# The low part of a split product, formed by an adding DMA in place of a GpSimd subtraction

### What does this kernel compute?

```python
# attention: a decayed linear recurrence over t, y[t] = q[t] . S_re[t]
# B, H, S, D = 4, 8, 768, 48; its 3072 tokens of 384 features are x
def _moe_ref(x, w_gate, w_val, w_out, rms_g):       # first network, d_ff 1536
    rms = np.sqrt(np.mean(x * x, axis=-1, keepdims=True) + 1e-06)
    xn = x / rms * rms_g
    g = xn @ w_gate
    silu = g * (1.0 / (1.0 + np.exp(-g)))
    val = xn @ w_val
    return (silu * val @ w_out).astype(np.float32)

def _moe2_ref(x, w_in, w_out):                      # second network, d_ff 2048
    h = x @ w_in
    g = np.maximum(h, 0.0) + np.log1p(np.exp(-np.abs(h)))
    return (g @ w_out).astype(np.float32)
```

### What was edited?

The low part of the first network's gated product is now formed in two pieces. ScalarE writes the negative of the high part to `pl`, and GpSimd's queue then issues a DMA that adds `hid` onto it. The next Silu into the same `hid` buffer, and the output product, wait for that DMA; its semaphore is split in two, by buffer. The first tile's two spilled output products, which worked on zeroed buffers, are left out, and with them the clearing of `pl`. GpSimd's loop over tiles is written out. The second network keeps its GpSimd subtraction.

```diff
             def lo(T, f):
-                pool.wait_ge(hi_done, F1 * T + f + 3)
-                pool.tensor_tensor(pl[:, f % 2, :], hid[:, f % 2, :], ph[:, f % 2, :].bitcast(F32),
-                                   ALU.subtract).then_inc(lo_done, 1)
+                pool.wait_ge(neg_done, F1 * T + f + 1)
+                pool.dma_start(pl[:, f % 2, :], hid[:, f % 2, :], accum_op=ALU.add).then_inc(lo_done[f % 2], 16)
...
             def silu(T, f):
                 act.wait_ge(gv_done, 2 * (F1 * T + f) + 1)
-                act.wait_ge(lo_done, F1 * T + f + 1)
+                need(act, lo_done[f % 2], 8 * F1 * T + 16 * (f // 2))
...
+            def neg(T, f):
+                act.wait_ge(hi_done, F1 * T + f + 3)
+                act.activation(pl[:, f % 2, :], ph[:, f % 2, :].bitcast(F32), ACT.Copy, scale=-1.0).then_inc(neg_done, 1)
...  (ScalarE's step: neg(3i) stands right behind hi(3i); neg(3i+1) behind y_copy(m, 0); neg(3i+2) behind xh_of)
-            dve.memset(pl[:, 0, :].bitcast(F32), 0.0).then_inc(lo_done, 1)
-            dve.memset(pl[:, 1, :].bitcast(F32), 0.0).then_inc(lo_done, 1)
...
             def out_of(T, f, first, final):
                 pe.wait_ge(hi_done, F1 * T + f + 3)
-                pe.wait_ge(lo_done, F1 * T + f + 3)
+                pe.wait_ge(lo_done[f % 2], 8 * F1 * T + 16 * (f // 2 + 1))
...
             def out_block(T, f):
+                if T == 0 and f < 2:
+                    return
                 if f < 2:
                     spill(T, f)
...
             for m in range(NJ):
-                pe.matmul(ybank[m][:, :], slab[:, 0, 0:P], ph[:, 0, :], start=True, stop=False)
+                last = pe.matmul(ybank[m][:, :], slab[:, 0, 0:P], ph[:, 0, :], start=True, stop=True)
+            last.then_inc(out_done, 2)
```

More of the change, by code:

```diff
@@ L233, in program @@
         gv_done, silu_done, p_done = sem("gv_done"), sem("silu_done"), sem("p_done")
-        hi_done, lo_done, out_done = sem("hi_done"), sem("lo_done"), sem("out_done")
+        hi_done, neg_done, lo_done, out_done = sem("hi_done"), sem("neg_done"), [sem(f"lo_done{i}") for i in range(2)], sem("out_done")
         y_act, y_dve, y_stored = sem("y_act"), sem("y_dve"), sem("y_stored")
@@ L549, in _ @@
                 w1_lo(f)
-            with pool.Fori(0, NT - 1) as T:
-                tile(T)
-            tile(NT - 1, last=True)
+            for T in range(NT):
+                tile(T, last=T == NT - 1)
             def lo2(T, f):
@@ L724, in step @@
                     hi(T, 3 * i)
+                    neg(T, 3 * i)
                 if last and i:
@@ L749, in step @@
                     y_copy(m, 0)
+                if T is not None:
+                    neg(T, 3 * i + 1)
                 if T is not None and i == 0:
@@ L761, in step @@
                     xh_of(x, par, col, T)
+                if T is not None:
+                    neg(T, 3 * i + 2)
                 if m is not None:
@@ L800, in exp_of @@
                 if isinstance(T, int) and T == 0 and f < 2:
-                    act.wait_ge(lo_done, F1 * NT + f + 1)
+                    act.wait_ge(lo_done[f % 2], 8 * F1 * NT)
                 else:
@@ L1555, in spill @@
                 pe.wait_ge(hi_done, F1 * T + i + 1)
-                pe.wait_ge(lo_done, F1 * T + i + 1)
+                pe.wait_ge(lo_done[i], 8 * F1 * T)
                 for m in range(NJ):
```

### What does the profiler show before the change?

How to read it: one execution, slowest core, us unless ns; L and a number is a source line. 1 busy time by engine, 2 the same in 40 slices (tenths; PEclk the granted TensorE clock), 3 DMA queues, 4 the chain that set the end, 5 groups by cost and what they waited for, 6 DMA issues and landing times.

```text
span 1173.4 us, 17259 instructions
## 1 busy us (share of the span) xinstructions
PE 1074.7 (92%) x5495; PEld 913.2 (78%) x5495; DVE 701.8 (60%) x2227; ACT 679.3 (58%) x1217; POOL 290.2 (25%) x260
## 2 busy tenths in 40 slices
PE   0456689999999999999999999989999999999997
PEld 0456678888888888888888878878888888888886
DVE  7798959999999999999999211212221313122211
ACT  5566646555555565665554333466666667676664
POOL 2211211111111111111111116733333333333332
PEclk9999999999999999999999999989999999999999
DMA  4988853433343443334332303320100101010000
GB/s 114 208 206 216 189 128 88 115 89 88 89 137 100 106 132 107 88 88 116 88 89 75 101 1 122 119 70 1 52 3 1 55 0 54 0 54 0 27 1 28
DMA packets 69051, 98.15 MB, mean 84 GB/s; under 512 B 5232, under 2 KB 58864, under 8 KB 68976
## 3 DMA queue, kind: packets, MB, share of 16 engines
q1 hardware_dynamic: 63792, 90.15, 27.0%
q0 software_dynamic: 5184, 7.08, 3.9%
HBM read 67.97 MB, written 29.24 MB: 83 GB/s over the span
## 4 chain that ended last, share of the span: by engine, by line
PE 34%; issue 26%; DVE 11%; DMA 11%; POOL 10%; ACT 6%; SPq 1%; POOLq 0%; DVEq 0%; ACTq 0%
PE gbank L1488 16%; POOL pl L556 10%; PE ybank L1488 10%; DMA rows_scratch<-pk 5%; DMA mm<-rows_scratch 4%; DVE prep L882 3%; PE sbank L1505 2%; DVE pk L882 2%; PE xbank L1517 2%; PE xbank L1516 1%; PE xbank L1520 1%; ACT L730 1%; PE xbank L1496 1%; DMA ytile<-in_w 1%; DVE state L1066 1%
## 5 line engine op out<-in xcount | busy, mean ns | idle before, releaser
L1488 PE MATMUL gbank<-xh,slab 128*128 128x512 f32 x1296 | 404.3, 393 | 1.5 <-ACT xh L641 1.5
L1488 PE MATMUL ybank<-ph,slab 128*128 128x512 f32 x1020 | 319.6, 395 | 4.8 <-ACT ytile L678 3.9
L1488 PEld LDWEIGHTS gbank<-xh,slab 128*128 128x128 f32 x1296 | 241.5, 189 | 50.2 <-ACT xh L641 1.7
L1488 PE MATMUL gbank<-xl,slab 128*128 128x512 f32 x648 | 253.3, 391 | 0.0
L1488 PEld LDWEIGHTS ybank<-ph,slab 128*128 128x128 f32 x1020 | 189.3, 189 | 42.9 <-issue 5.6
L531 POOL TENSOR_TENSOR pl<-hid,ph 128x512 fp32r<-128x512 f32 x72 | 99.7, 1384 | 461.4 <-ACT ph L671 461.4
L1488 PE MATMUL ybank<-pl,slab 128*128 128x512 f32 x510 | 199.6, 391 | 0.0
L556 POOL TENSOR_TENSOR pl<-hid,ph 128x512 fp32r<-128x512 f32 x96 | 125.6, 1309 | 268.0 <-ACT ph L817 268.0
L1368 DVE SCALAR_TENSOR_TENSOR hid<-gbank,hid 128x512 f32<-128x512 f32 x72 | 49.7, 691 | 214.4 <-ACT hid L808 214.4
L1488 PEld LDWEIGHTS gbank<-xl,slab 128*128 128x128 f32 x648 | 122.0, 188 | 26.2
L1488 PEld LDWEIGHTS ybank<-pl,slab 128*128 128x128 f32 x510 | 96.2, 189 | 20.8
(11 more groups left out here) (155 smaller groups left out, 1604.0 us busy)
## 6 DMA issues: line engine op xcount, KB each, us to landing
rows_scratch<-pk SPq DMA_DIRECT2D x24, 771.0 KB, 4.9
mm<-rows_scratch SPq DMA_DIRECT2D x96, 192.8 KB, 4.5
a_in<-in_a SPq DMA_DIRECT2D x24, 384.0 KB, 4.9
kq_in<-in_kq SPq DMA_DIRECT2D x24, 384.0 KB, 5.9
ytile<-in_w SPq DMA_DIRECT2D x36, 192.0 KB, 4.7
slab<-in_w POOLq DMA_DIRECT2D x36, 192.0 KB, 5.7
prep<-in_w SPq DMA_DIRECT2D x32, 192.0 KB, 2.5
y_scratch<-ytile SPq DMA_DIRECT2D x7, 768.0 KB, 5.4
```

The source lines that it names most:

```text
L1488: last = pe.matmul(out, slab[:, slot + part, cols], x, start=f, stop=l)
```

### How fast was the old version?

| | |
|---|---|
| time, median of 3 runs | 1174.3 us (1172.87 to 1177.24) |
| profiled execution: its time, its span | 1175.1 us, 1173.4 us |
| PE (TensorE) busy | 1074.7 us, 92% |
| DVE (VectorE) busy | 701.8 us, 60% |
| ACT (ScalarE) busy | 679.3 us, 58% |
| POOL (GpSimd) busy | 290.2 us, 25% |
| chain that ended last | PE 34%, issue 26%, DVE 11%, DMA 11%, POOL 10%, ACT 6% |

### Did it help?

New time over old: 0.9954, so close to no change.

The changed kernel takes 1169.9 us (median of 16 runs, 1166.1 to 1172.3) against 1175.7 us for the kernel before beside it (16 runs, 1172.9 to 1179.8). The ratio is 0.9954, 95% interval 0.9944 to 0.9964: about 5.4 us faster. The profiled execution took 1171.4 us, with a span of 1169.7 us.

The account below looks back on a forecast made before the run. TensorE was taken to bound the kernel where the change acts. The terms -4.1 - 2.5 + 3 + 2 gave about -2 us; leaning a little further down, the forecast was 1171 us, range 1162 to 1184.

Parts of the forecast that it names:

- Two output products removed: At the start, leaving out two output blocks on zeros was to save 2 x 2.07 = 4.1 us of TensorE.
- VectorE's relief: Attention stretch: without GpSimd's subtractions VectorE is freed some 3 us a step; TensorE gets back 1 to 4 us in all.
- The reload's contention: Attention stretch: the reload of rows shares DMA engines with the new traffic, adding 1 to 3 us.
- The adding DMA's landing: Each block's 256 KB adding DMA was estimated to take 6 to 8 us, the low part landing at 10 to 12.
- My 12.5 us until the low part is wanted: Output blocks: a low part is wanted 12.5 us after its value block ends, so the DMA lands just in time.
- the strongest way to the other side: Adding DMAs land in 10 us, each of 72 blocks waits about 0.5 us: some 1200 us; slower by over 0.5%: 0.23.
- The turn to the second network: There the gap is only 8.3 us, so TensorE should wait 2 to 4 us once.

### Why was the prediction right, and where its terms were not?

I had forecast 1171 us with a range of 1162 to 1184 us, some 3 us below the 1174.3 us known then, and 1169.9 us were measured, 0.46% or 5 to 6 us faster than before. Direction and size hold. Of the four terms of the sum, though, one had the wrong sign, one was too small, one did not show, and the one for the turn to the second network was about 1 us in place of 3.

The main cause of the measured gain is that GpSimd no longer runs an elementwise instruction on SBUF operands beside VectorE. With the two products on zeros kept, the negation and the adding DMA in place of the subtraction took the kernel from 1174.7 to 1166.9 us (ratio 0.9933). With the products left out on both sides the same trade is worth the ratios 1.0037 and 0.9954. With hardly any low-part work on GpSimd (32 of 512 columns) and no DMA the kernel took 1164.9 us (0.9925). And the change with GpSimd adding the two tensors itself, its negation and waits untouched, took 1182.9 us.

- **Two output products removed, -4.1 us: the wrong sign.** I took TensorE's blocks as its bound everywhere. In the first step of the first network it is not: VectorE has a step of attention work and is late for the masks. The kernel before with only the products left out took 1178.4 us, about 4 us more; the change with the products kept 1166.9 us, some 3 us less. TensorE waits 2.56 us for the masks in the changed kernel, and behind that wait its granted clock is 0.50 from 171 to 181 us, the lower of its two levels (1.2 against 2.4 GHz), which makes 0.80 on average over the 26 us from 170 us on. The Trainium skill, page "TensorE: Matmul & The Clock Gate", Part 1, says that the clock is halved by default and that activity releases it; by that rule, the trace agrees: it fell after an idle wait and rose again while TensorE was at work (busy 9.5 of the 10 us from 171 us on). The products on zeros did useful work of another kind: they filled TensorE's time until VectorE had caught up.
- **VectorE's relief, -1 to -4 us, 2.5 in the sum: too small.** The mechanism was right, a VectorE instruction standing still beside GpSimd's subtraction (1.45 us in place of 0.35). With the products kept the adding DMA takes the whole kernel down by 0.67%, 7.9 us, and the stretch from the first network's start to the last attention transposes by 6 to 9 us. The step that failed is the one from VectorE's hold to TensorE's time: I called TensorE's waits for state and reload small, and by the profile's list they are (6.4 us). Counted from start to start, TensorE's transposes of rows began 9.6 us late in sum in the kernel before and 2.0 us late with the adding DMA and the products kept, so most of the gain stands in front of them. VectorE was busy 86 of 90 us in the attention stretch, and it was the engine behind: it waited 0.5 us for reloaded rows before and 10.5 us in the changed kernel.
- **The reload's contention, +1 to +3 us: not seen.** Store and reload of rows have medians of 5.4 and 4.4 us on the page, where they had 4.9 and 4.5. With only 32 of 512 columns subtracted, so without the DMA's traffic or the negation, the kernel took 1164.9 us, against 1166.9 us with them, and the intervals of the two ratios (0.9925 and 0.9933) overlap. It would have come with more traffic: 192 KB more per block put 8 to 10 us on.
- **The adding DMA's landing, 6 to 8 us: right for one block in three.** It took 0.85 us on GpSimd and 3.4 us more in the median, 4.2 us in all. But in the attention stretch every third one lands in 6.3 to 8.1 us, as the one issued at 435.03 us, within the reload of rows at 433.72, in 7.9 us. TensorE waited for none of these. My 12.5 us until the low part is wanted left out the attention's matmuls between the blocks: measured from the value block's end it is 18 us in the median, and 12.5 us only behind the attention. So the strongest way to the other side, a wait of each block, did not come: TensorE waited for the adding DMA only twice, 2.2 us in all.
- **The turn to the second network, +2 to +4 us: right in kind, and about 1 us in size.** Of the two waits for the adding DMA, 2.2 us together, one lies at the turn (1.2 us) and the other earlier in the last tile (1.0 us). The wait for ScalarE's copy of `ybank`, the last output bank, right behind the turn fell from 3.9 to 2.6 us, so the stretch behind attention grew by 1.1 us only. When the last tile was reordered so that the two waits went, the copy's wait was 5.3 us and the kernel took 1171.2 us. The turn is set by ScalarE, which waits for the last block of the second network's weights before its table load: with that block's copies moved behind the copy of `ybank`, the kernel before took 1166.9 us and had no such wait. I had not looked for what ends last there.

A term of the wrong sign, one too small, one too large and one that did not show came out near the right sum: that the forecast was right is in large part luck. The change is two opposed ones. The adding DMA alone is worth 0.67%, and leaving out the products takes about 0.2% of the time back (0.4% in the kernel before).

The best version found keeps the adding DMA and the products, issues the last tile's negation and DMA first, and handles the last block of weights behind the copy of `ybank`. It took 1159.7 us, ratio 0.9873 to the kernel before.

### What carries over to other kernels?

Before work is taken off the bounding engine, look at whether the engine that feeds it is ahead at that place. If it is not, the work turns into a wait, and what stands behind the wait can cost more than the work did: here 4.1 us of matmuls were saved, and a 2.6 us wait with ten us at half the clock came in their place. An elementwise GpSimd instruction with SBUF operands is not off the path just because GpSimd is idle three quarters of the time: compare the same VectorE instruction with and without it alongside, and if VectorE is nearly full, an adding DMA onto a negative that ScalarE writes is a cheap way out, as long as the low part is wanted some ten us later. A list of waits by idle time understates many short ones; distances between starts show them. Removing a wait shows a gain only when the next one behind it, here ScalarE's chain at the turn, has gone too.

### What did the runs show of the hardware that I had not expected?

- Whether a VectorE instruction pays for GpSimd's instruction goes by what it reads. In the kernel before, this is the timeline around one subtraction: the low part of x (one operand in PSUM) runs through in its usual 0.56 us, and the two products into `pk` behind it (both operands in SBUF) pay: as a group they have a mean of 776 ns in the attention stretch, and 551 ns in the changed kernel.

```profile
452.87 1.33 POOL L531 TENSOR_TENSOR pl<-hid,ph 128x512 fp32r<-128x512 f32 x1 [5.95 <-ACT ph L671]
453.20 0.56 DVE L1130 TENSOR_TENSOR xl<-sbank,xh 128x384 fp32r<-128x384 f32 x1
453.68 1.41 DVE L882 TENSOR_TENSOR pk<-prep,kq_in 128x384 f32<-128x384 f32 x2
```

  The Trainium skill, page "SBUF — State Buffer", section "Who interferes with whom", says that a VectorE instruction with two SBUF inputs contends with a GpSimd instruction that reads SBUF, and that one with at most one SBUF input does not, outside the two-port modes. By that rule, the trace agrees. How long the hold lasts, the sharpest case shows: in the version where GpSimd adds the two tensors itself, a product over three elements, 0.15 us otherwise, started at 442.25 us and took 1.28 us, to 443.53 us, and GpSimd's addition ran from 441.70 to 443.51 us. The issue of the adding DMA, 0.85 us on GpSimd, holds nothing of the kind: the groups have their short means there.
- A 256 KB adding DMA within SBUF lands 3.4 us after its issue in the median (3.3 at least, 8.1 at most). The long ones come regularly: of the 54 from 170 to 650 us, 18 land in 6.3 to 8.1 us, about one every 26 us, as the one issued at 435.03 us, beside the reload of rows and the loads of attention's inputs. In the last tile, beside the loads of the second network's weights and input, most take 4.0 to 4.4 us and the longest 6.9.
- A wait costs more than its length. In the kernel before, the 3.9 us wait at the turn left a clock of 0.86 over the 25 us around and behind it; with the last block of the second network's weights handled later, the wait was gone, the clock stayed at 1.00, and the stretch from the last attention transposes to the second network's fourth bank shortened by 6.0 us (118.3 to 112.3).
